# A fused attention, channel-mix and token-mix kernel on one core: loads moved, one output store shared by two queues, column pairs reordered

## What was changed

The 384-column pairs become the first and the last one. The load of V goes ahead of the last chunk, and its buffer gets another address. The load of v of batch 0 waits for keys in place of queries. The subtraction 1 - mu moves behind `norm1` in the list. The second half of the output tiles of the last pair is issued by the queue of ScalarE. Some slots of stores of early pieces, of the attention steps in the first three chunks, and the counts of idle turns are other ones, and the items of the first u stand one slot later.

```diff
--- before.py
+++ after.py
@@ -38,7 +38,7 @@
 CHUNK, CHUNKS, TPC = 384, 3, 3
 NCH = PAIRS * CHUNKS
 CB = 512
-PAIRS_B = ((0, 384), (768, 384), (1536, 512), (2560, 512), (3584, 512))
+PAIRS_B = ((0, 384), (768, 512), (1792, 512), (2816, 512), (3840, 384))
 NB = len(PAIRS_B)
 QH = 4
 QW = QH * D
@@ -69,7 +69,7 @@
 NG, NU = 2, 4
 NPROD = 7
 PIECES = 2 * 2 * NG * NU
-EARLY, FIRST_AT, EARLY_AT = 18, (23, 31, 38, 45), (0, 6, 11, 17, 23, 33, 40)
+EARLY, FIRST_AT, EARLY_AT = 18, (23, 31, 38, 45), (0, 5, 10, 15, 23, 30, 36)
 SLOTS_P = 3
 RW, RH = 11, 3
 MIX_AT = (9, 10, 12, 14)
@@ -77,7 +77,7 @@
 WEIGHTS_AFTER = {"pp": 4, "sm1": 2}
 
 
-IDLE_TURNS = {"first": 24, (0, "scores2"): 96, (0, "outB"): 48}
+IDLE_TURNS = {"first": 24, (0, "scores2"): 112, (0, "outB"): 36}
 
 
 FIRST, MIDDLE, LAST = range(3)
@@ -99,8 +99,8 @@
 
 
     if kind == FIRST:
-        third = batch_slots(15, 17, 19, 20, 21, 22, 23, 25, 26, 28, 30, 34, 36)
-        fourth = batch_slots(37, 38, 40, 41, 42, 43, 44, 45, 47, 49, 50, 53, 55)
+        third = batch_slots(15, 17, 20, 22, 23, 24, 25, 26, 28, 29, 31, 34, 36)
+        fourth = batch_slots(37, 38, 40, 42, 43, 44, 45, 46, 47, 49, 50, 53, 55)
     else:
         third = batch_slots(6, 8, 11, 13, 15, 16, 17, 19, 21, 23, 25, 28, 30)
         fourth = batch_slots(32, 33, 35, 37, 38, 39, 40, 42, 45, 47, 50, 53, 55)
@@ -176,11 +176,12 @@
             items += [("e_lo", places.index(s - 1)), ("e_store", places.index(s - 1))] if s - 1 in places else []
         if kind == LAST:
             items += PIECE_ITEMS.get(s, [])
+            items += [("b_v_load",)] if s == 12 else []
         if last_chunk:
 
             us = lambda *ks: [("us", 0, k) for k in ks]
-            items += {0: [("b_loads",)], 3: [("b_v",)], 4: [("u", 0, 0), ("u", 0, 1)], 5: [("u", 0, 2), ("u", 0, 3)],
-                      6: [("u", 0, 4), ("u", 0, 5)], 7: [("u", 0, 6), ("u", 0, 7)], 8: [("b_ring",)],
+            items += {0: [("b_loads",)], 3: [("b_v",)], 5: [("u", 0, 0), ("u", 0, 1)], 6: [("u", 0, 2), ("u", 0, 3)],
+                      7: [("u", 0, 4), ("u", 0, 5)], 8: [("u", 0, 6), ("u", 0, 7), ("b_ring",)],
                       11: us(0, 1), 12: us(2, 3), 13: us(4, 5), 14: us(6, 7), 15: us(8, 9, 10),
                       16: us(11, 12, 13)}.get(at, [])
     return items
@@ -197,7 +198,9 @@
         if step == "scores1":
             items += [("q0",), ("load_z", 1, 0), ("load_z", 1, 1), ("load_p", 1)]
         elif step == "pv":
-            items += [("load_v", 1), ("omu",)]
+            items.append(("load_v", 1))
+        elif step == "norm1":
+            items.append(("omu",))
         elif step == "a":
             items.append(("q0_tails",))
         for _ in range(WEIGHTS_AFTER.get(step, 0)):
@@ -445,7 +448,7 @@
     v4 = sb("v4", [P, PAD + S + PAD], F32R)
     acc = [sb("acc0", [P, CT, 2, CB])]
     with ExitStack() as early:
-        v_stage = sb("v_stage", [P, S], scope=early)[:, :]
+        v_stage = sb("v_stage", [P, 2 * S], scope=early)[:, S:2 * S]
     u_t = sb("u_sums", [P, 2, 2, CB])
     with ExitStack() as early:
         x2_t.append(sb("x2_tiles_first", [P, CT, CB], scope=early))
@@ -1387,6 +1390,22 @@
         for p, item in b_plan():
             do_b(item, p)
 
+    def store_out(eng, p, k, quads=None):
+
+        nt, half = sum_place(*TILES[k])
+        lo, w = tokens(p, half)
+        eng.wait_ge(turn_ok, len(TILES) * p + k + 1)
+        for quad in quads or (range(2) if shared_out(p, k) else range(4)):
+            to = out.rearrange("b s d -> (b s) d")[lo:lo + w, nt * P + 32 * quad:nt * P + 32 * quad + 32]
+            eng.dma_start(to.rearrange("(m t) d -> t m d", t=32),
+                          turn_place(p, k)[32 * quad:32 * quad + 32, :].rearrange("t (m d) -> t m d", d=32)
+                          ).then_inc(out_done[min(k, 1)], 16)
+
+    def shared_out(p, k):
+
+
+        return p == NB - 1 and k >= 4
+
     block = ctx.enter_context(nc.Block())
 
     full = (TT - 1) * P
@@ -1535,9 +1554,12 @@
                 sp.wait_ge(mix_ok, 4 * NCH)
                 pieces_stored(sp)
                 load_x2(0, 0)
+                load_x2(0, 1)
+            elif item[0] == "b_v_load":
+                sp.wait_ge(att.x_act, 2 * B)
+                sp.wait_ge(att.x_dve, 2 * B)
                 for i in range(4):
                     sp.dma_start(v_stage[i * NP:(i + 1) * NP, :], vv).then_inc(v_in, 16)
-                load_x2(0, 1)
             elif item[0] == "b_ring":
                 sp.wait_ge(moe_ps, MOE_GROUPS * (NCH - 1) + NFA)
                 for e in range(RW):
@@ -1568,16 +1590,7 @@
             elif item[0] == "x_load":
                 load_x2(*item[1:])
             elif item[0] == "out":
-                p, k = item[1:]
-                nt, half = sum_place(*TILES[k])
-                lo, w = tokens(p, half)
-                no = len(TILES) * p + k
-                sp.wait_ge(turn_ok, no + 1)
-                for quad in range(4):
-                    to = out.rearrange("b s d -> (b s) d")[lo:lo + w, nt * P + 32 * quad:nt * P + 32 * quad + 32]
-                    sp.dma_start(to.rearrange("(m t) d -> t m d", t=32),
-                                 turn_place(p, k)[32 * quad:32 * quad + 32, :].rearrange("t (m d) -> t m d", d=32)
-                                 ).then_inc(out_done[min(k, 1)], 16)
+                store_out(sp, *item[1:])
 
         everything(sp, first, do_a, do_b)
         sp.wait_ge(out_done[0], 64 * NB)
@@ -1603,8 +1616,9 @@
             pool.wait_ge(att.p_in, 64 * n)
             nc.gpsimd.tensor_scalar(att.pz[:, :, :], att.pz[:, :, :], SCALE, None, ALU.mult).then_inc(att.p_scaled, 1)
 
+        pool.wait_ge(att.k0_in[0], 16 * 2)
+        load_first_v(pool)
         pool.wait_ge(att.q0_in[0], 16 * 4)
-        load_first_v(pool)
 
         def load_w(i):
             src, _, a = w_chunks[i]
@@ -1758,6 +1772,7 @@
                 act_x2_split(act, g + item[2], item[1])
             elif item[0] == "b_v":
                 act.wait_ge(v_in, 64)
+                act.wait_ge(piece_stored[0], 16 * len(range(0, PIECES - EARLY, SLOTS_P + 1)))
                 nc.scalar.activation(v4[:, PAD:PAD + S], v_stage, ACT.Copy).then_inc(v_hi, 1)
             elif item[0] == "us":
                 act_us(act, 0, item[2])
@@ -1773,6 +1788,8 @@
                 act_split2(act, p, *item[1:])
             elif item[0] == "seed":
                 act_seed(act, p, *item[1:])
+            elif item[0] == "out" and shared_out(*item[1:]):
+                store_out(act, *item[1:], quads=(2, 3))
             elif item[0] == "us":
                 act_us(act, *item[1:])
             elif item[0] == "g_evac":
```

## What the kernel has to compute

```python
# 1 attention through 32 packed tokens (softmax over scale * scores)
p_packed = sm_attn(p, k, v)
x = sm_attn(q, p_packed, p_packed)          # -> (B, S, 512)
# 2 channel mix
x_prev = x shifted by one token, zero first
xk = mu_k * x + (1 - mu_k) * x_prev
xr = mu_r * x + (1 - mu_r) * x_prev
k = maximum(xk @ w_k, 0)                    # w_k 512 x 1024
x = sigmoid(xr @ w_r) * (k * k @ w_v)
# 3 token mix and a second MLP
h = x.transpose(0, 2, 1) @ U @ V            # rank 32, V is 32 x 576
u = x + h.transpose(0, 2, 1)
out = u + maximum(u @ w_ch1, 0) @ w_ch2     # 512 -> 2048 -> 512
```

## The kernel as it stood

| What | Value |
|---|---|
| time of the profiled execution | 1382.45 us |
| its span | 1380.5 us |
| TensorE busy | 1321.9 us (96%) |
| VectorE busy | 958.7 us (69%) |
| ScalarE busy | 701.4 us (51%) |
| TensorE busy in 0 to 60 us | 11.80 + 16.29 + 12.92 us |
| TensorE busy in 560 to 590, 590 to 620 us | 28.42, 25.48 us |
| TensorE matmuls in 760 to 780, 780 to 800 us (both 384-column pairs) | 108, 116 |
| TensorE matmuls in 880 to 900 us (end of the second 384 pair) | 101 |
| TensorE matmuls in 1180 to 1200 us (512 pair to 512 pair) | 83 |
| TensorE matmuls in 1060 to 1080 us (within a 512 pair) | 90 |

### Its profile

One profiled execution on the slowest core, in us unless ns is written; L12 is line 12 of the kernel. 1 busy time (PEld: TensorE's weight loads), 2 busy tenths in 40 slices (PEclk: granted clock), 3 DMA queues, 4 the chain that ended last, 5 costly groups with the idle time before them and its releaser, 6 DMA issues.

```text
span 1380.5 us, 21487 instructions
## 1 busy us (share of the span) xinstructions
PE 1321.9 (96%) x7662; PEld 1133.7 (82%) x7662; DVE 958.7 (69%) x1559; ACT 701.4 (51%) x1232; POOL 209.4 (15%) x290
## 2 busy tenths in 40 slices
PE   6799999989998999989999999999999999999997
PEld 5677878878887888878999999888887888788885
DVE  3878878777877876675566765956568575866556
ACT  2456664555555466443545554645355444645352
POOL 5630112222121103422001100200011000200000
PEclk8899999999999999999999999999999999999999
DMA  9645465736465422983888899787666887578755
GB/s 223 146 85 83 130 125 141 149 103 130 123 139 133 99 49 80 282 247 100 261 252 265 249 270 320 238 238 216 199 222 182 260 227 213 182 206 210 219 191 128
DMA packets 439112, 252.50 MB, mean 183 GB/s; under 512 B 314496, under 2 KB 359584, under 8 KB 439008
## 3 DMA queue, kind: packets, MB, share of 16 engines
q1 hardware_dynamic: 432800, 239.25, 64.0%
q0 software_dynamic: 3824, 11.30, 2.7%
q10 hardware_dynamic: 2384, 0.59, 0.2%
HBM read 201.25 MB, written 49.81 MB: 182 GB/s over the span
## 4 chain that ended last, share of the span: by engine, by line
PE 51%; DVE 2%; DMA 1%; issue 1%; SPq 0%; ACT 0%; DVEq 0%; ACTq 0%
PE bank L1144 25%; PE bank L1230 23%; PE bank L887 1%; DMA w_ring<-w_parts 1%; PE bank L1041 1%; PE bank L873 1%; PE bank L852 1%; DVE u_parts L1105 0%; DVE acc L1278 0%; DVE hid_parts L1259 0%; DMA v_stage<-in_moe_V 0%; ACT hid_parts L1253 0%; SPq L1527 0%; DMA x_scratch<-x 0%; PE bank L969 0%
## 5 line engine op out<-in xcount | busy, mean ns | idle before, releaser
L1230 PE MATMUL bank<-hid_parts,w_ring 128*128 128x512 f32 (+1 forms) x1680 | 355.5, 369 | 4.9 <-issue 2.3
L1144 PE MATMUL bank<-u_parts,w_ring 128*128 128x512 f32 (+1 forms) x1680 | 354.0, 368 | 1.0 <-DVE hid_raw L1189 0.8
L1230 PEld LDWEIGHTS bank<-hid_parts,w_ring 128*128 128x128 f32 x1680 | 303.2, 188 | 55.6 <-issue 14.9
L1144 PEld LDWEIGHTS bank<-u_parts,w_ring 128*128 128x128 f32 x1680 | 304.8, 188 | 41.1 <-issue 1.3
L1253 ACT ACTIVATE hid_parts<-hid_raw 128x512 fp32r<-128x512 f32 (+1 forms) x280 | 164.9, 589 | 143.8 <-PE bank L1230 143.2
L1259 DVE TENSOR_TENSOR hid_parts<-hid_raw,hid_parts 128x512 fp32r<-128x512 f32 (+1 forms) x280 | 187.1, 674 | 64.1 <-ACT hid_parts L1253 60.7
L873 PE MATMUL bank<-xk_hi,wk_hi 128*128 128x384 f32 x384 | 132.7, 346 | 0.4 <-DVE x L947 0.4
L873 PE MATMUL bank<-xk_lo,wk_hi 128*128 128x384 f32 x384 | 129.5, 337 | 0.0
L873 PE MATMUL bank<-xk_hi,wk_lo 128*128 128x384 f32 x384 | 129.4, 337 | 0.0
L907 ACT ACTIVATE square<-bank 128x384 f32<-128x384 f32 x96 | 47.0, 489 | 143.9 <-PE bank L873 129.0
L887 PE MATMUL bank<-wv_hi,k_hi 128*128 128x512 f32 x288 | 113.6, 394 | 0.0
(11 more groups left out here) (171 smaller groups left out, 1921.6 us busy)
## 6 DMA issues: line engine op xcount, KB each, us to landing
w_ring<-w_parts SPq DMA_DIRECT2D x560, 256.0 KB, 3.6
w_parts<-early_out SPq DMA_DIRECT2D x21, 896.0 KB, 5.0
w_parts<-piece_out SPq DMA_DIRECT2D x11, 896.0 KB, 4.6
x_scratch<-x SPq DMA_DIRECT2D x144, 64.0 KB, 2.0
kq_parts<-in_k SPq DMA_DIRECT2D x112, 72.0 KB, 2.8
kq_parts<-in_q SPq DMA_DIRECT2D x112, 72.0 KB, 2.4
v_rows<-in_v SPq DMA_DIRECT2D x56, 128.0 KB
x_tiles<-x_scratch SPq DMA_DIRECT2D x6, 1024.0 KB, 6.6
```

The source lines that it names most:

```text
L1144: last = nc.tensor.matmul(to, wring[:, e % RW, ct, a, :], uc[:, pos, b, ct, 0:w], start=(pos in FRESH and ct == 0 and a == 0 and b == 0), ...
L1230: last = nc.tensor.matmul(role(st, j, BANK_OF[pos])[:, 0:w], wring[:, e % RW, j, a, :], hid[:, no % RH, b, 0:w], start=(pos in FRESH and i ...
```

## Expected

The prediction took TensorE to bound nearly the whole span. Its terms, 5 (start) + 5 (load of V) + 4 (end) + 0.5 (order of pairs), gave 14.5 us, so 1368 us, between 1363 and 1374.

## On the chip

Change in run time: -1.6%.

The changed kernel takes 1361.17 us, the median of four runs (1360.42 to 1364.13), against 1383.37 us before (four runs, 1382.36 to 1387.72): the ratio is 0.9838, 95% interval 0.9811 to 0.9864. That is 22 us faster. The profiled execution of the changed kernel is the one of 1364.13 us, with a span of 1362.2 us; it shows 18.3 us of the gain.

A forecast was written before the change was run, and what follows sets the result against it.

The forecast's parts named there:

- the start: Start of the kernel: TensorE's wait for v and VectorE's wait at constants shrink, 6 us less about 1 us.
- the load of V: Last chunk of phase A: early V removes TensorE's wait and a lowered clock, 6 us less 1 us.
- the end: End of the kernel: two queues halve the store issues of the last four tiles, and tiles are narrower, about 4 us.
- the order of the pairs: Hand-overs between column pairs: a second pair with less pressure on the weight ring gains 0.5 us.
- lowered clock: Last chunk of phase A: twelve matmuls after the wait for V took 3.84 us against 2.28; 1.5 us comes back.
- the new short wait for the first tile of x: Last chunk of phase A, with V early: a new short wait takes back 1 us.
- asking for v earlier: Start: v shares the transfer engines with the queries, so 3 us of TensorE's 5.1 us wait go.
- moving 1 - mu: Start: VectorE no longer sits at the constants of part 2 before the scores, some 3 us go.
- weight splits: First chunk: later waits for weight splits on GpSimd take back about 1 us of the gain at the start.
- halving the issues: End: two queues halve the output store issues of the last four tiles, part of about 4 us.
- narrower tiles: End: the last tiles are narrower, part of about 4 us.
- a slowdown of 17 us: First chunks and last 384 pair: late TensorE queue plus weight ring starving cost over 17 us; chance of slower 0.02.

## Afterwards

### Why the prediction was wrong

**The main cause was not in the sum.** The prediction priced four places (the start, the load of V, the end and the order of the pairs), 14.5 us together, and put the new slots of the early weight pieces at nothing without a reason. An early piece is a piece of the last part's weights that is prepared and stored to DRAM during phase A; its slot is its place in the list that all engines follow. Half of the measured 22 us comes from one of these numbers, and that is the main cause of the outcome: the fourth early piece of each middle pass stands in slot 15 in place of 17. Its store then goes into SyncE's queue ahead of ten loads of v, which take about 9 us to issue. Before, ScalarE waited 6.4 and 6.5 us for that store, because the next piece needs the same buffer, and TensorE waited 3.6 and 3.7 us for ScalarE in the two middle passes and ran below full clock behind each wait (granted clock 0.83 and 0.71 in the 10 us from 290 and from 440 us). The kernel before with this one number changed took 1373.0 us against 1384.1 us; the changed kernel with it put back took 1373.0 us against 1361.2 us. The wait stood in the profile before, as TensorE's longest in total (8.8 us in three waits for ScalarE's squares); it was not followed back past the square to what held ScalarE up. The two runs move the whole piece and not its store alone, so the link through the queue is read from the traces.

**The load of V: the mechanism was right, the take-back mis-sized.** The prediction said 4.5 us of wait and 1.5 us of lowered clock would go, less 1 us. With V loaded late again the kernel took 1366.1 us, 5.0 us more, and TensorE waited 5.2 us for it. On TensorE's timeline the early load wins 5.9 us behind chunk 11 and loses 1.9 us on the way to it, where V's four issues take 2.4 us of a full SyncE queue. The loss came there, and not as the new short wait for the first tile of x that was forecast: the only wait left in the last chunk is 0.4 us.

**The start: the size was right by luck, the step for v was wrong.** The forecast was 6 us, 3 of them from asking for v earlier and 3 from moving 1 - mu, less 1 us for weight splits. The first matmul of the key product did come 6.0 us earlier. But the transfers of v only displaced those of the queries, for which TensorE now waits 4.8 us (a load of queries took 7.2 us to land with v early, and 4.2 us with v late, the medians of eight), and the matmuls with v began at 23.4 us against 22.3 us before. With v asked for late again the kernel took 1361.0 us: nothing lost. Putting 1 - mu back took 1363.4 us, which its interval doesn't separate from 1361.2, and left the first key matmul at 50.1 us; so neither move alone carries the lead. In the changed kernel's trace VectorE starts the second scores 4.0 us earlier (27.44 against 31.48 us), since 1 - mu no longer stands ahead of them. Its chain over them takes 11.2 us against 14.5 us, the mixing behind it 3.0 us more, and TensorE's idle turns ahead of the key product no longer outlast its inputs (before, 48 of them held it until 56.6 us, some 1.6 us after its first inputs were there). The pieces replace one another. With 1 - mu put back the constants that it needs landed at 29.4 us and not at 31.2, so the scores started only 2.5 us later, and the mixing was short. With v asked for late the chain took 14.4 us, but the mixing was short too. This split is read from the traces; the idle turns were not tried alone.

**A loss in chunk 4 was missed.** Of a lead of 7.7 us only 2.5 us remained there. From the first gate matmul of chunk 3 to that of chunk 4 takes 54.5 to 55.0 us in five of the six traces with the new start (the changed kernel and the five runs that put something back in it), and 52.9 us in the sixth, that with v asked for late, against 49.8 and 51.9 us in the two with the old start. Some 2 us of this are TensorE's clock: from 217.5 to 227.5 us, behind waits of 2.1 and 2.3 us (0.4 and 2.1 us before), the granted clock is 0.83 in the changed kernel, and it stays at 1.00 in the whole stretch of the sixth trace and of the kernel before. The rest goes with the new start and is not settled. SyncE issues 46 loads of the attention and one store in that stretch, over 35 us from 170.6 us on, the stores of x and of an early piece stand behind them, and ScalarE waits 5.7 us for the latter (2.8 us before). That this queue sets the pace is argued from these figures; the run with 1 - mu put back, which was meant to test it, removed no lead. The change also gave other slots to the steps of the attention in this stretch, and no run tried them alone.

**The end: right in kind, a little too large.** The forecast was 4 us from halving the issues and from narrower tiles. From the last matmul to the end of the span the time fell from 10.1 to 6.8 us, 3.3 us. With the old order of pairs, where the last tiles are wide, it is 7.6 us, so by these traces 2.5 us are from the second queue and 0.8 us from the width. The Trainium skill, "DMA: Bandwidth & Descriptors", section "Issuing engines are not separate DMA queues", says that issuing from several engines saves only the time of the issue; the trace agrees, as SyncE's last issues ended 5.5 us behind the last transpose before and end 2.6 us behind it now (1349.70 + 10.56 = 1360.26 against 1357.68 us).

**The order of the pairs: a loss in most traces, undecided in time.** A gain of 0.5 us was forecast. The last narrow pair waited 2.4 us for its weight ring, and phase B took 719.6 us against 716.5 us before. In the five traces with the new order phase B takes 715.7 to 719.6 us and is the longer the more TensorE waits for the ring (0.2 to 2.4 us), in the three with the old order 715.9 to 716.5 us. With the old order put back the kernel took 1359.7 us, but its interval overlaps that of the changed kernel. I had named this starving only as part of a slowdown of 17 us, and left it out of the sum.

Between the same matmuls on TensorE's two timelines, before and after, the difference of the profiled pair adds up: +6.0 us at the start, +1.7 in the first chunks, -5.2 on the way to chunk 4, +12.1 in chunks 5 and 8, where the slot acts, -1.8 on the way to chunk 11, +5.8 from there to chunk 12, where the wait for V was, -0.5 on the way to phase B, -3.1 in phase B, +3.3 at the end, 18.3 us. The medians differ by 22.2 us: the profiled execution of the changed kernel was the slowest of its four, 3.0 us above their median, and that of the kernel before lay 0.9 us below its own.

### What to carry to other kernels

Take the longest wait of the bottleneck engine first and follow it back until something outside the chain of compute is reached; here "TensorE waits for a square" meant "a store stands behind ten loads in the queue of SyncE". In an in-order queue that issues at 0.6 to 1.2 us each, a store that frees a buffer belongs ahead of a batch of loads that nobody needs yet, and a few more issues put into a full stretch of it show up later at nearly their full length. Every number that a diff changes has to be priced, those of a list of slots too, and a transfer moved ahead can move another one behind, as v did with the queries here.

### What the runs showed of the hardware

A standstill of TensorE of 3.6 us cost 5.5 us: in the 20 us around it (280 to 300 us) the granted clock was 0.91, that is, part of the stretch ran at 1.2 GHz in place of 2.4 GHz, and 1.00 where the wait was gone.

Four mixing instructions of VectorE took 5.24 us in the changed kernel, where GpSimd's four subtractions of a weight tile ran from 45.38 to 48.14 us, in their midst, and 2.20 us in the run with v asked for late, where the same subtractions had ended 0.8 us before they began. One of the four took the whole excess, 3.64 us from 44.91 us on, in the timelines of VectorE and GpSimd of the changed kernel:

```profile
44.91 3.64 DVE L828 SCALAR_TENSOR_TENSOR mixed<-x,mu,mixed 128x384 f32<-128x384 f32 x1
```

```profile
44.84 0.57 POOL L1617 TENSOR_SCALAR p_parts<-p_parts 128x128 f32<-128x128 f32 x1
45.38 2.76 POOL L1648 TENSOR_TENSOR wr_lo<-stage_x,wr_hi 128x256 fp32r<-128x256 f32 x4
```

This swallowed the 3 us that VectorE had won before. The Trainium skill, "GPSIMD Engine Reference", section "1. Specifications", has the two engines share interfaces to SBUF, with contention for VectorE instructions of two SBUF inputs among others. By that rule the mixing, which reads two tensors, would suffer, and the trace agrees with 5.24 against 2.20 us. No run here moved GpSimd's work alone.
